# Last attention group's product with V taken tile by tile, ranks kept along partitions, row lists in one fp32r pass, weight products between the gathers' landings

**Profile.** The page is one execution under the profiler, slowest core; times in us unless marked ns, Lnnn a source line. Parts: engine busy times, 40 slices in busy tenths (PEclk is TensorE's granted clock), DMA queues, the critical chain, the costliest instruction groups (busy, mean ns, idle before and its releaser), DMA issues. The chain is left out here.

```text
span 746.6 us, 10990 instructions
## 1 busy us (share of the span) xinstructions
PE 672.4 (90%) x4092; PEld 558.2 (75%) x4092; DVE 380.2 (51%) x626; ACT 331.1 (44%) x598; POOL 229.4 (31%) x305
## 2 busy tenths in 40 slices
PE   3899999999999994699999999999999998837977
PEld 2767677677776762699999999999999997614334
DVE  4586776858676875643535353434453441103222
ACT  5575667667676774014435353444243431102002
POOL 8846446281735000150130405050504132200000
PEclk9999999999999997569999999999999999958997
DMA  8900221303021000046371809090827359987994
GB/s 202 380 17 22 65 65 21 86 3 84 22 64 43 1 22 22 8 106 220 113 204 64 254 11 305 3 293 25 256 62 223 94 192 317 319 323 282 335 341 169
DMA packets 71138, 105.23 MB, mean 141 GB/s; under 512 B 30968, under 2 KB 39160, under 8 KB 70704
## 3 DMA queue, kind: packets, MB, share of 16 engines
q1 hardware_dynamic: 62336, 86.17, 34.7%
q0 software_dynamic: 8752, 18.38, 10.4%
HBM read 87.54 MB, written 16.99 MB: 140 GB/s over the span
## 5 line engine op out<-in xcount | busy, mean ns | idle before, releaser
L880 POOL DMA_INDIRECT y_sums<-y_rows,give x32 | 52.0, 1625 | 207.5 <-ACT y_rows L987 190.2
L450 DVE TENSOR_REDUCE row_max<-psum_a 128x1 f32<-128x768 f32 x96 | 91.6, 955 | 44.7 <-PE psum_a L549 44.3
L362 ACT ACTIVATE probs<-psum_a,row_max 128x768 f32<-128x768 f32 x96 | 86.6, 902 | 35.8 <-DVE row_max L450 34.9
L903 PE MATMUL psum_c<-x_hi,w_parts 128*128 128x416 f32 x256 | 91.5, 357 | 0.7 <-DVE x_lo L1031 0.7
L905 PE MATMUL psum_c<-x_lo,w_parts 128*128 128x416 f32 x256 | 90.7, 354 | 0.0
L904 PE MATMUL psum_c<-x_hi,w_parts 128*128 128x416 f32 x256 | 90.3, 353 | 0.0
L1047 DVE SCALAR_TENSOR_TENSOR h_lo<-psum_c,h_hi 128x416 fp32r<-128x416 f32 x64 | 37.8, 591 | 95.1 <-ACT h_hi L997 70.5
L1512 DVE TENSOR_TENSOR w_parts<-w_plain,w_parts 128x2048 fp32r<-128x2048 f32 x30 | 68.6, 2289 | 32.6 <-ACT w_parts L1490 32.6
L559 PE MATMUL psum_a<-ident,probs 128*128 128x128 f32 x576 | 81.9, 276 | 2.8 <-DVE p_t L454 2.3
L903 PE MATMUL psum_c<-h_hi,w_parts 128*128 128x416 f32 x224 | 79.9, 357 | 0.0
L997 ACT ACTIVATE h_hi<-psum_c 128x416 fp32r<-128x416 f32 x64 | 33.2, 518 | 103.1 <-PE psum_c L905 92.7
(11 more groups left out here) (234 smaller groups left out, 1071.3 us busy)
## 6 DMA issues: line engine op xcount, KB each, us to landing
w_plain<-in_moe_w SPq DMA_DIRECT2D x32, 1024.0 KB
w_plain<-in_moe_w SPq DMA_DIRECT2D x13, 2048.0 KB, 20.0
soft_extra<-in_moe_w SPq DMA_DIRECT2D x2, 2048.0 KB, 17.5
y_sums<-zeros POOLq DMA_DIRECT2D x13, 256.0 KB, 9.8
early_room<-in_q SPq DMA_DIRECT2D x16, 192.0 KB, 4.1
early_room<-in_k SPq DMA_DIRECT2D x16, 192.0 KB, 4.1
early_room<-in_v SPq DMA_DIRECT2D x16, 192.0 KB, 2.5
x_rows<-x_all SPq DMA_DIRECT2D x8, 384.0 KB, 3.6
```

Source lines behind the costliest of these rows:

```text
L362: nc.scalar.activation(probs[step % RING][:, :, :], sc[step % 2], ACT.Exp, bias=row_max[:, step % 4:step % 4 + 1], accum_out=den[:, step % ...
L450: nc.vector.tensor_reduce(row_max[:, step % 4:step % 4 + 1], sc[step % 2], AX.XY, ALU.max, negate=True).then_inc(max_done, 1)
L880: nc.gpsimd.indirect_dma_start(out=dram["y"], out_offset=bass.IndirectOffsetOnAxis(ap=give[:, t:t + 1], axis=0), in_=y_rows[:, t, :], in_o ...
L903: nc.tensor.matmul(out, hi, a_hi, start=first, stop=False)
```

**Old kernel.**

| quantity | value |
|---|---|
| time, median of 3 runs (lowest, highest) | 745.59 us (745.2, 746.47) |
| the profiled execution: its own time is its span | 746.6 us |
| busy: TensorE, VectorE, ScalarE, GpSimd | 90%, 51%, 44%, 31% |
| attention's last p_t copy ends; block ends, routing's first operation starts | 281.45; 289.58 us |
| first gather starts; first expert's x_hi starts | 314.64; 325.79 us |
| idle of VectorE before the first operation of routing, of experts | 0.94, 0.40 us |
| six transpose records of 128 columns on TensorE at 280.00 us | 0.85 us |
| granted clock 260 to 282, 290 to 327, 327 to 335, 335 to 620 us | 1.00, 0.50, 0.78, 1.00 |
| TensorE busy 380 to 620 us | 240.0 us |

**Task.**

```python
# 1. attention within clusters
mask = q_assign[:, :, :, None] == k_assign[:, :, None, :]
scores = np.where(mask, scale * q @ k.T, -1e9)
attn = exp(scores - max) / (sum + 1e-9);  x = attn @ v
# 2. top-2 mixture of experts with noisy gates
noisy = x @ w_gate + log1p(exp(x @ w_noise)) * noise
top2, top2_w = two best experts of each token and their softmax weights
for e in range(E):
    for j in range(2):
        rows = top2[:, j] == e
        out[rows] += top2_w[rows, j, None] * (relu(x[rows] @ w1[e]) @ w2[e])
# 3. soft mixture of experts
logits = x @ phi;  d = softmax(logits, 0);  slots = d.T @ x
per expert: relu(slots @ w1) @ w2;  out = softmax(logits, 1) @ slot_out
```

**Modification.**

- The last group's product with V is cut into three tiles of 128 columns, done at steps 94, 96 and 98, each as soon as its copies are in. Its output takes PSUM bank 7, and the turning back of the last two groups takes bank 6.
- The ranks come from sums over a partition's own 12 tokens (running sums on VectorE) and from one 8-column count per partition, summed over the partitions before it on TensorE.
- The row lists' operands are stored as fp32r, so TensorE's products for the lists take them in that type. The products for the weights stay in fp32, and are dealt out between the landings of the four gathered tiles.
- The tokens' weights are computed after the lists' operands instead of before the ranks. The list's weights are copied out after the first chunk's x_lo.
- Four blocks end without GpSimd's drain, and the experts' counters are loaded by two single loads in place of one double load.

The diff's core (the same block argument changes in all four stages, and every caller of chunk_range changes alike):

```diff
...
+    LAST_PV_AT = [STEPS - 2 + 2 * tile for tile in range(HALF)]
...
-        pv = psum[:, 6, 0:HALF * P]
         prep = psum[:, 7, :]
-        back = prep[:, 0:HALF * P]
-        gate_ps = prep[:, HALF * P:HALF * P + GS * GE].rearrange("p (x e) -> p x e", e=GE)
+        GROUPS = 2 * s.UNITS
+
+        def pv_of(group):
+            return (psum[:, 6, :], prep)[group == GROUPS - 1][:, 0:HALF * P]
+
+        def back_of(group):
+
+            bank = (prep, psum[:, 6, :])[group >= GROUPS - 2]
+            return bank[:, 0:HALF * P], bank[:, HALF * P:HALF * P + GS * GE].rearrange("p (x e) -> p x e", e=GE)
...
-                    nc.scalar.activation(out_t[:, :], pv, ACT.Copy).then_inc(out_copied, 1)
+                    nc.scalar.activation(out_t[:, :], pv_of(step // GS - 2), ACT.Copy).then_inc(out_copied, 1)
...
+                    back, gate_ps = back_of(group)
...
-                    if group >= 0 and group < 2 * s.UNITS:
+                    if group >= 0 and group < GROUPS - 1:
...
-                                last = nc.tensor.matmul(pv[h * D:(h + 1) * D, :], v_raw[par][:, h, c, :], p_t[group % 2][:, c, h, :],
+                                last = nc.tensor.matmul(pv_of(group)[h * D:(h + 1) * D, :], v_raw[par][:, h, c, :], p_t[group % 2][:, c, h, :],
...
+                if step in LAST_PV_AT:
+                    group, tile = GROUPS - 1, LAST_PV_AT.index(step)
+                    cols = slice(tile * P, (tile + 1) * P)
+                    pe.wait_ge(copied_a, group * GS + 2 * tile + 2)
+                    pe.wait_ge(copied_b, group * GS + 2 * tile + 2)
+                    if tile == 0:
+                        pe.wait_ge(x_done, group - 1)
+                    par = group // 2 % 2
+                    for c in range(T):
+                        for h in range(2):
+                            last = nc.tensor.matmul(pv_of(group)[h * D:(h + 1) * D, cols], v_raw[par][:, h, c, :], p_t[group % 2][:, c, h, cols],
+                                                    start=(c == 0), stop=(c == T - 1), tile_position=(0, h * D))
+                    if tile == HALF - 1:
+                        last.then_inc(pv_done, 1)
                 if n % GS == 1 and step >= 2 * GS:
                     group = step // GS - 2
+                    back, gate_ps = back_of(group)
                     pe.wait_ge(out_copied, group + 1)
                     if group > 0:
...
         chosen = run[0][:, 8:, :]
...
-        ranks = psum[:, 6, 0:NT * E].rearrange("p (t e) -> p t e", t=NT)
+        above = psum[:, 6, 0:E]
         totals = psum[:, 7, 0:E]
         lists_ps = psum[0:s.TILE, 0, 0:s.COLS]
...
-        block = ctx.enter_context(nc.Block())
+        block = ctx.enter_context(nc.Block(no_gpsimd_drain=True))
...
             pe.wait_ge(run_ready, 1)
-            flat = lambda y: y.rearrange("p t e -> p (t e)")
-            nc.tensor.matmul(flat(ranks), k["before"][:, :], flat(chosen), start=True, stop=False)
-            nc.tensor.matmul(flat(ranks), k["ones"][:, :], flat(run[2][:, 7:7 + NT, :]), start=False, stop=True)
-            nc.tensor.matmul(totals, k["ones"][:, :], run[2][:, 7 + NT, :], start=True, stop=True).then_inc(ranks_done, 1)
+            nc.tensor.matmul(totals, k["ones"][:, :], picked[:, :], start=True, stop=True)
+            nc.tensor.matmul(above, k["before"][:, :], picked[:, :], start=True, stop=True).then_inc(ranks_done, 1)
...
+            v.tensor_reduce(picked[:, :], chosen.rearrange("p t e -> p e t"), AX.X, ALU.add).then_inc(run_ready, 1)
             for j in range(4):
                 a, b = run[(0, 1, 2, 1)[j]], run[(1, 2, 1, 2)[j]]
-                ins = v.tensor_tensor(b[:, 8:, :], a[:, 8:, :], a[:, 8 - 2 ** j:8 + NT - 2 ** j, :], ALU.add)
-                if j < 3:
-                    step(ins)
-            ins.then_inc(run_ready, 1)
-
-            dve.wait_ge(exp_ready, 1)
-            step(v.tensor_scalar(tot[:, :], expo[:, :], 1.0, 1e-9, ALU.add, ALU.add))
-            step(v.reciprocal(value[:, 1, 0, :], tot[:, :]))
-            step(v.tensor_tensor(value[:, 1, 1, :], value[:, 1, 0, :], expo[:, :], ALU.mult))
+                step(v.tensor_tensor(b[:, 8:, :], a[:, 8:, :], a[:, 8 - 2 ** j:8 + NT - 2 ** j, :], ALU.add))
+
             dve.wait_ge(ranks_done, 1)
-            step(v.tensor_copy(rank[:, :, :], ranks))
-            step(v.tensor_copy(n_e[:, :], totals))
-
             thr = k["thresh"][:, :].rearrange("p (a c) -> p a c", a=1)
-            step(v.tensor_tensor(ccmp[:, :, :], n_e[:, :].rearrange("p (a c) -> p a c", c=1).to_broadcast([P, E, s.STEPS + 1]),
+            step(v.tensor_tensor(ccmp[:, :, :], totals.rearrange("p (a c) -> p a c", c=1).to_broadcast([P, E, s.STEPS + 1]),
                                  thr.to_broadcast([P, E, s.STEPS + 1]), ALU.is_ge))
...
-            step(v.scalar_tensor_tensor(rank[:, :, :], row3(offs[:, :]), float(s.CHUNK), rank[:, :, :], ALU.mult, ALU.add))
+            step(v.scalar_tensor_tensor(base[:, :], offs[:, :], float(s.CHUNK), above, ALU.mult, ALU.add))
+            step(v.tensor_tensor(rank[:, :, :], run[2][:, 7:7 + NT, :], row3(base[:, :]), ALU.add))
...
+            dve.wait_ge(exp_ready, 1)
+            step(v.tensor_scalar(tot[:, :], expo[:, :], 1.0, 1e-9, ALU.add, ALU.add))
+            step(v.reciprocal(value[:, 1, 0, :], tot[:, :]))
+            step(v.tensor_tensor(value[:, 1, 1, :], value[:, 1, 0, :], expo[:, :], ALU.mult))
...
+    left, right, col_hot, value = shared.lists
...
+        WEIGHTS_TO = (PAIRS // 2, PAIRS // 2 + 3, PAIRS // 2 + 7, PAIRS)
...
-        block = ctx.enter_context(nc.Block())
-
-        def chunk_range(eng, regs, e):
-
-            eng.load(regs, counts[0:1, :, e:e + 1].rearrange("p a c -> p (a c)"))
-            return [nc.s_assert_within(eng.snap(reg), low, high, skip_runtime_bounds_check_because="the routing's counts are in these bounds")
-                    for reg, low, high in zip(regs, (1, e), (s.STEPS + 1, s.CHUNKS - 1))]
+        block = ctx.enter_context(nc.Block(no_gpsimd_drain=True))
+
+        def chunk_range(eng, e):
+
+            return (eng.value_load(counts[0:1, 0, e:e + 1], min_val=1, max_val=s.STEPS + 1),
+                    eng.value_load(counts[0:1, 1, e:e + 1], min_val=e, max_val=s.CHUNKS - 1))
 
...
-        registers = lambda eng, name: [eng.alloc_register(f"{name}_{x}") for x in ("chunks", "before")]
...
-            for m in range(PAIRS):
-                if m % NT == 0:
-                    pe.wait_ge(right_ok, m // NT + 1)
-                last = nc.tensor.matmul(weights_ps, left[:, m, :], col_hot[:, m, :], start=(m == 0), stop=(m == PAIRS - 1))
-            last.then_inc(weights_done, 1)
+            done = 0
             for t in range(TT):
+                for m in range(done, WEIGHTS_TO[t]):
+                    if m % NT == 0:
+                        pe.wait_ge(right_ok, m // NT + 1)
+                    last = nc.tensor.matmul(weights_ps, left[:, m, :].bitcast(F32), col_hot[:, m, :], start=(m == 0), stop=(m == PAIRS - 1))
+                    if m == PAIRS - 1:
+                        last.then_inc(weights_done, 1)
+                done = WEIGHTS_TO[t]
                 pe.wait_ge(gathered[t], 16)
...
+            for c in range(KC):
+                turn_lo(0, c, x_first[c])
             dve.wait_ge(weights_done, 1)
             nc.vector.tensor_copy(list_weights[0:TL, :], weights_ps)
-            for c in range(KC):
-                turn_lo(0, c, x_first[c])
             for q in (2, 3):
...
-        for wide in (s.TILE, s.COLS, s.COLS):
-            views.append(self.soft_room[:, at:at + pairs * wide].rearrange("p (m n) -> p m n", n=wide))
+        for name, wide, dt in (("list_left", s.TILE, F32R), ("list_right", s.COLS, F32R), ("list_hot", s.COLS, F32)):
+            views.append(self.nc.alloc_sbuf_tensor_at(name, [P, pairs, wide], dt, offset=self.early_at + at * 4))
             at += pairs * wide
-        views.append(self.soft_room[:, at:at + 2 * pairs].rearrange("p (a j t) -> p a j t", a=2, j=2))
+        views.append(self.nc.alloc_sbuf_tensor_at("list_value", [P, 2, 2, s.NT], F32, offset=self.early_at + at * 4))
         assert at + 2 * pairs <= min(self.soft_room.shape[1], self.cols)
+        self.lists = views
...
+            shared.early_at = -(-nc.sbuf_base // 32) * 32
...
```

More of the change, by code:

```diff
@@ L627, in routing @@
         chosen = run[0][:, 8:, :]
+        picked = sb("picked", [P, E])
+        base = sb("base", [P, E])
         rank = sb("rank", [P, NT, E])
@@ L634, in routing @@
         left, right, col_hot, value = shared.list_parts()
-        n_e = sb("n_e", [P, E])
         ccmp = sb("ccmp", [P, E, s.STEPS + 1])
@@ L776, in experts @@
     PAIRS = 2 * s.NT
-    left, right, col_hot, value = shared.list_parts()
+    left, right, col_hot, value = shared.lists
     with ExitStack() as ctx:
@@ L809, in experts @@
         back_done, y_ok_a, y_ok_b = sem("y_back_done"), sem("y_ok_a"), sem("y_ok_b")
-        block = ctx.enter_context(nc.Block())
```

(26 more changed lines are left out.)

**Effect.** The kernel needs nearly the same time, 0.42% less.

The changed kernel took 743.06 us (median of 20 runs, 738.64 to 746.97) and the kernel before 745.68 us (20 runs, 741.97 to 750.52). The ratio is 0.9958, 95% interval 0.994 to 0.9976: about 3.1 us faster, between 1.8 and 4.5.

What follows compares the result with a forecast made beforehand. One serial path from the last attention group through routing, lists and gather to the first expert's input was taken as the bound, with TensorE full afterwards; 0.3 + 1.6 + 2.2 + 0.5 = 4.6 us won gives 741.0 us, range 738.2 to 743.6.

Steps and rivals of the forecast that it cites:

- V by tile: Attention's end, last product with V: one tile stays behind the last copy, two go ahead on full TensorE; 0.3 us won.
- Ranks: Routing, first running sum to threshold comparison, 3.24 us: sums run beside TensorE's products, two copies go; about 1.6 us won.
- Lists: Row lists: with one pass for two TensorE ends about 0.9 us behind VectorE, not 3.1; 2.2 us won.
- Weight products between the landings: List products and transposes before the first expert: all stay ahead of TensorE's last transposes, so reordering wins 0.
- Blocks without GpSimd's drain: Four block ends: 0.5 us won, a guess from idle gaps of 0.9 and 0.4 us.
- Counter loads: Experts' counters loaded separately: costs 0, hidden behind a full TensorE.
- The feared case: TensorE's clock returns some 10 us later, costing 5 us, and V tiles cost 1 us net: about 747 us; slower 0.04.

Runs made afterwards that it cites:

- plain parts alone: Kernel before with only single checked counter loads and no GpSimd drain at the blocks' ends; 746.59 us, ratio 1.0012.
- changed kernel, other load counts: Changed kernel with TensorE's counter loads varied: two at experts 1, 4, 7, one at 2, 5, four at 3, 6; 744.29 us, ratio 0.9985.

**Why the prediction was right, and which terms were off.**

The forecast was 741.0 us, 4.6 us faster, in a range that reaches to 743.6 us; measured are 743.06 us and a gain of 3.1 us. The main cause of the outcome is the shorter chain from the last copy of attention's probabilities to the first gather, which fetches the first expert's rows. Two of its links carry it: the row lists in one fp32r pass (2.3 us; with them put back to fp32 the gather started 2.34 us later) and the ranks along partitions (1.5 us). A kernel with only these two and the plain parts started its gather 3.69 us earlier and took 4.3 us less (3.1 to 5.7). Term by term:

- **V by tile, 0.3 us forecast: right.** The step said that TensorE was full there, so that two tiles pushed ahead of the last copy of turned probabilities would give back most of what the last tile saves. Measured with the tiles alone: that copy 2.16 us later, the product's own copy out 0.40 us earlier. Reading only the 4.09 us that became 1.53 would have given 2.56 us.
- **Ranks, 1.6 us: right.** From the sum of the one-hot rows to the first product with the ranks it took 4.77 us (296.42 to 301.19) before and 3.25 us (294.46 to 297.71) after, 1.52 us less. The chain's own work shrank little; the products moved beside the running sums, and two copies out of PSUM went.
- **Lists, 2.2 us: right.** The step was that TensorE with half its records keeps up with VectorE. The finished row list followed VectorE's last operand after 0.89 us in place of 3.18, 2.29 us less. The page "FP8 and Floating Point Precision" of the Trainium skill (section TensorE Precision Notes) says that true FP32 takes four passes through the array; the trace shows 48 records for the 24 fp32 products and 24 for the same 24 in fp32r, so it agrees that fp32 takes more than one pass, and doesn't show four.
- **Weight products between the landings, 0: nearly right.** The 24 products for the lists' weights were dealt out between the arrivals of the gathered rows. TensorE's work ahead of the last transposes is the same, and it was the bound; dealing it out gave 0.20 us.
- **Blocks without GpSimd's drain, 0.5 us: wrong in its place and its size.** This was the step with no row behind it. Idle gaps at two blocks' ends were taken for the drain's cost. They were 0.94 and 0.40 us, and are 1.02 and 0.46 us without it; with the plain parts alone the gather started 0.14 us later. What the drain did cost stood at the end of the experts' block, where the forecast read nothing: there SyncE had waited 4.6 us for the others and waits 0.2 us now, and TensorE's first product of the last stage comes 4.95 us behind the load of its input in place of 6.15, 1.20 us less. The six other kernels without the drain show 1.02 to 1.18 us less. No counter is loaded between that load and that product, so the other plain part has no place there.
- **Counter loads, 0, "hidden behind a full TensorE": wrong.** Busy 240 of 240 us, TensorE still has a queue that must reach the next instruction in time. With two single loads with a check of bounds in place of one double load every expert's first product came 0.12 us later (39.77 us apart for 39.65), in all 0.74 us from expert 1's to expert 7's (238.64 us for 237.90). With one load at an expert the spacing was 39.65 us again, with four 41.1 us. Whether the second load or the check of its bounds costs more wasn't parted: with one load both are gone.
- **The clock.** The feared case, a return 10 us late, did not come. TensorE went up from half clock (granted clock 0.50) about 4.4 us after the first expert's first product in place of 3.6 us, and expert 0 took 0.30 us longer (41.82 us for 41.52). Of that 0.12 us are the loads at its end. The other 0.18 us are put down to the clock, which no run changed by itself. With the lists back in fp32 full clock came 5.4 us into expert 0, and it took 42.28 us, which points the same way.

The measured terms are 0.40 + 1.52 + 2.29 + 0.20 - 0.14 = 4.27 us at the first expert's input, which is also what the traces show there, less 0.30 in expert 0 and 0.74 in the rest: 3.23 us at expert 7's first product. The experts' block end gives 1.20 us back: 4.43 us. The measured gain of 3.1 us has an interval from 1.8 to 4.5, so this sum fits at its upper end. The front gave what was forecast. That the whole comes so near to the forecast 4.6 us is luck in part: the loads and the longer first expert took 1.04 us, the block's end gave 1.20, and the prediction had neither.

The same sum for every kernel, from its one profiled execution, beside its measured gain, in us:

| kernel | at expert 7's first product | with the block's end | measured gain (95%) |
|---|---|---|---|
| changed kernel | 3.23 | 4.43 | 3.1 (1.8 to 4.5) |
| ranks and lists, plain parts | 2.68 | 3.70 | 4.3 (3.1 to 5.7) |
| V tiles and dealing, plain parts | -0.48 | 0.68 | 1.1 (0.1 to 2.2) |
| V tiles, plain parts | -0.63 | 0.39 | 1.6 (0.1 to 3.2) |
| plain parts alone | -1.07 | 0.05 | -0.9 (-2.2 to 0.4) |
| changed kernel, lists in fp32 | 0.39 | 1.50 | 1.6 (0.3 to 3.1) |
| changed kernel, other load counts | 0.90 | 2.08 | 1.1 (-0.7 to 3.0) |

Without the block's end three kernels lie outside their intervals, all to the fast side. With it all seven lie inside. That is support and no proof: no run puts the drain back alone, and the kernel before has one profiled execution. What else the stretch behind expert 7's first product holds (136.1 to 140.2 us in single executions) stays open.

**What to carry to other kernels.**

Work taken from behind a dependency and put in front of it on an engine that is full there is worth only the gaps that it fills: count both sides. A small product whose operands another engine makes in turn should cost less than their making, and then it costs next to nothing; here one pass for two turned a 3.2 us tail into 0.9 us. An engine that is 100% busy by its records can still be short of instructions at a loop's head, so count register loads there and look at the spacing of the loop's first products, not at its busy share. A part of a change that is called plain still has a price at every place that it touches: here it was looked for at two block ends, where there was none, and stood at a third.

**What the runs showed of the hardware that was not expected.**

- **Register loads are not free on a full TensorE.** One, two and four checked loads ahead of an expert gave 39.65, 39.77 and 41.1 us: the second costs 0.12 us, and two more cost 1.3 us, about 0.65 us each. One load gives the same spacing as the double load of the kernel before; no run has an expert without any.
- **GpSimd's drain costs time only at some block ends.** Without it the idle gaps behind attention and behind the routing were no shorter (1.02 and 0.46 us for 0.94 and 0.40). At the end of the experts' block, behind GpSimd's last scatter, SyncE's wait for the others fell from 4.6 to 0.2 us, and TensorE's next product came 1.02 to 1.20 us earlier behind its load in all seven kernels without the drain.
- **An early clock can be worth nothing.** In the run with the plain parts alone TensorE was back at full clock when the first expert began, where in the kernel before that came 3.6 us into the expert, and still expert 0 took 41.63 us (326.69 to 368.32, 0.12 us of it the loads at its end) for 41.52. The timeline of that run:

```profile
326.69 0.46 PE L897 MATMUL psum_c<-x_hi,w_parts 128*128 128x416 f32 x1 [0.72 <-DVE x_lo L1023]
...
328.05 4.48 DVE L1504 TENSOR_TENSOR w_parts<-w_plain,w_parts 128x2048 fp32r<-128x2048 f32 x2
...
332.45 1.08 DVE L1039 SCALAR_TENSOR_TENSOR h_lo<-psum_c,h_hi 128x416 fp32r<-128x416 f32 x2
...
333.09 0.46 PE L897 MATMUL psum_c<-x_hi,w_parts 128*128 128x416 f32 x1 [1.60 <-DVE h_lo L1039]
```

VectorE's two cuts of the weights (4.48 us) stand ahead of its first h_lo, and the faster TensorE ran into them and waited 1.60 us. In the kernel before, with the clock up later, TensorE had no wait there (8.00 us busy of 8.00 from 327 to 335 us). So the time that the early clock won went into that wait.
- **A short wait can be followed by a slow stretch.** In the run with ranks and lists alone TensorE waited 2.1 us for the last gather near 628 us, and the granted clock was 0.66 in the 5 us behind it. In the other profiled executions a wait of 1.1 to 2.3 us at the same place had no such dip in the windows looked at (changed kernel, kernel before, and the runs with the tiles and dealing and with the plain parts). It may be one reason why single executions scatter.

```profile
625.00:630.00 5.00, 2.94 (x14) 1.89 (x12) 0.00 (x0) 0.69 (x1) 0.38 (x1) 1.00 1.02 319
630.00:635.00 5.00, 5.00 (x18) 3.58 (x19) 0.59 (x1) 0.52 (x1) 1.27 (x1) 0.66 1.03 401
```

These two lines are the windows view of that run: the same TensorE, busy 2.94 of 5 us and then 5.00, with the clock down only in the second.
